# Attention values in float32 column tiles, unsplit scores in two tiles, and token tiles of 256 and 4 x 512

### What does this kernel compute?

```python
# q, k, v: (4 batches, 8 heads, 576, 64) float32; tau = 0.02
scores = q @ k.T / 8
scores = where(scores >= max(scores) - tau, scores, -1e9)
attn = exp(scores - max(scores)); attn /= sum(attn) + 1e-9
x = (attn @ v), heads side by side            # 2304 tokens x 512
h = x @ w_in                                  # 512 -> 2048
y = (h * tanh(softplus(h))) @ w_out           # 2048 -> 512
a = y @ w_gate                                # 512 -> 1536
out = (a * sigmoid(a) * (y @ w_val)) @ w_out2 # 1536 -> 512
```

### What was edited?

Five things. The tiles become 256, 512, 512, 512 and 512 tokens. All values are computed as those of tile 0 were: float32, unsplit, the two heads of a pair in column tiles of 64, from a copy of the transposed attention weights that ScalarE and VectorE make by turns (later tiles) or ScalarE alone (tile 0). Transposes go by pair and block of 128 queries, so a block that holds queries of both heads is turned once. Scores of tiles 0 and 1 are unsplit float32; the later ones stay split. The weights' parts are stored over three tiles (unit number modulo 3), and tiles 1 and 2 load and split again those not yet stored; the first splits' low parts are GpSimd's.

```diff
-TILES = (384, 448, 512, 512, 448)
+TILES = (256, 512, 512, 512, 512)

+def blocks_of(J):
+    return 2 * queries(2 * J) // P
+
+def groups_of(J):
+    n = blocks_of(J)
+    return [range(n)] if n <= 4 else [range((n + 1) // 2), range((n + 1) // 2, n)]
+
+def turns_of(J):
+    turns = []
+    for group in groups_of(J):
+        if len(group) <= 2:
+            turns += [(group, (0, 1)), (group, (2, 3)), (group, (4,))]
+        else:
+            turns += [(group, (key,)) for key in range(KC)]
+    return turns

+def heads_in(C):
+    J, b = CHUNK[C]
+    n = queries(2 * J)
+    return [2 * J + e for e in range(2) if b * P < n * (e + 1) and (b + 1) * P > n * e]

+WHOLE_TILES = 2
+def copied_on_vector(T):
+    return T >= TURN0[ALONE_PAIRS] and T % 2 == 0

+KEEP = 3
 def kept_at(u):
-    return u % 2
-RAW = [G for G in range(2 * UNITS) if G // UNITS <= kept_at(G % UNITS)]
+    return u % KEEP
+RAW = [G for G in range(KEEP * UNITS) if G // UNITS <= kept_at(G % UNITS)]
 def low_on_vector(r):
-    return r % 2 == 1
+    return r % 2 == 1 and r >= W_RING

-        v_raw, _ = sb("v_raw", [P, 2, KC, DH])
-        v_sp, _ = sb("v_sp", [P, 2, KC, P], F32R)
-        p_hi, _ = sb("p_hi", [P, KC, BANK], F32R)
-        p_lo, _ = sb("p_lo", [P, KC - 1, BANK], F32R)
-        moved, _ = sb("moved", [P, BANK])
+        v_f, _ = sb("v_f", [P, SLOTS, KC, DH])
+        p_f, _ = sb("p_f", [P, KC, 2 * BANK])

             def scores(C):
...
+                if 2 * J < WHOLE_HEADS:
                     for half in range(2):
                         rows = slice(half * DH, (half + 1) * DH)
+                        for H in heads_in(C):
+                            q, k = qk_of(H)
+                            left = n * (H % 2)
+                            q0, q1 = max(b * P, left), min((b + 1) * P, left + n)
+                            last = nc.tensor.matmul(s_banks(C)[q0 - b * P:q1 - b * P, half, :], q[rows, q0 - left:q1 - left],
+                                                    k[rows, half * HALF:(half + 1) * HALF], start=True, stop=True)

-            def values(H):
...
-                for c in range(KC - 1):
-                    nc.tensor.matmul(to, v_sp[:, e, c, :], p_hi[:, c, 0:n], start=c == 0, stop=False)
-                    nc.tensor.matmul(to, v_sp[:, e, c, :], p_lo[:, c, 0:n], start=False, stop=False)
-                last = nc.tensor.matmul(to, v_sp[:, e, KC - 1, :], p_hi[:, KC - 1, 0:n], start=False, stop=True)
+            def values(J, part):
...
+                for key in keys:
+                    for e in range(2):
+                        last = nc.tensor.matmul(to[e * DH:(e + 1) * DH, 0:n], v_f[:, (2 * J + e) % SLOTS, key, :],
+                                                p[:, key, e * n:(e + 1) * n], start=key == 0, stop=key == KC - 1)

-            def v_high(H):          # ScalarE
-            def p_high(H, i):       # ScalarE
-            def head_shift(H):      # ScalarE
-            def p_low(H, i):        # VectorE
-            def head_add(H):        # VectorE
-            def v_low(H):           # GpSimd
+            def p_copy(J, i):       # ScalarE or VectorE: one copy of a turn, PSUM to p_f
+            def x_copy(J):          # ScalarE: values of a pair, PSUM to x_raw
```

More of the change, by code:

```diff
@@ L52, in queries @@
     return piece_of(H)[3]
[L55 to L71, removed]
-CHUNK, FIRST, TURN0, USE0 = [], [], [], []
[L75 to L82, removed]
@@ new lines, in turns_of, with uses_of @@
+def turns_of(J):
[6 more added lines that the diff above has]
+    return turns
+ALL_PAIRS = PAIRS * len(PIECES)
+ALONE_PAIRS = PAIRS * (LAST_OF[0] + 1)
+ALONE_HEADS = 2 * ALONE_PAIRS
+def uses_of(J):
+    return len(turns_of(J)) + (J >= ALONE_PAIRS)
+CHUNK, FIRST, TURN0, USE0 = [], [], [], []
+for _J in range(ALL_PAIRS):
+    FIRST.append(len(CHUNK))
+    CHUNK += [(_J, b) for b in range(blocks_of(_J))]
+    TURN0.append((TURN0[-1] + len(turns_of(_J - 1))) if _J else 0)
+    USE0.append((USE0[-1] + uses_of(_J - 1)) if _J else 0)
@@ L104, in woven, with last_turn, last_chunk @@
+FIRST.append(len(CHUNK))
+TURN0.append(TURN0[-1] + len(turns_of(ALL_PAIRS - 1)))
+ALONE_USES = USE0[ALONE_PAIRS]
+def heads_in(C):
+    J, b = CHUNK[C]
+    n = queries(2 * J)
+    return [2 * J + e for e in range(2) if b * P < n * (e + 1) and (b + 1) * P > n * e]
+def last_turn(C):
+    J, b = CHUNK[C]
+    return J, max(i for i, (group, _) in enumerate(turns_of(J)) if b in group)
+def last_chunk(H):
+    return max(C for C in range(FIRST[H // 2], FIRST[H // 2 + 1]) if H in heads_in(C))
 def woven(H):
@@ L106, in woven, with split, parts @@
     return H - ALONE_HEADS
-def turns_before(H):
-    return TURN0[H] - TURN0[ALONE_HEADS]
-USE = [(H, i) for H in range(HEADS * len(PIECES)) for i in range(uses_of(H))]
+USE = [(J, i) for J in range(ALL_PAIRS) for i in range(uses_of(J))]
+WHOLE_TILES = 2
+WHOLE_HEADS = HEADS * (LAST_OF[WHOLE_TILES - 1] + 1)
+def split(H):
+    return H - WHOLE_HEADS
+def parts(J):
+    return KC if J < ALONE_PAIRS else 1
+def copied_on_vector(T):
+    return T >= TURN0[ALONE_PAIRS] and T % 2 == 0
 def x_place(k):
@@ L213, in attention @@
         alone = tile == 0
+        whole = tile < WHOLE_TILES
         near = 0.15 if alone else 0.5
@@ L216, in attention @@
             H = HEADS * a + h
-            if alone:
-                add("SP", 0.8, 2, ("load_qk", H), (("scores", chunks_of(H - SLOTS)[-1]) if H >= SLOTS else None, 0.1))
-                add("SP", 0.8, 2, ("load_v", H), (("values_two", (H - SLOTS) // 2), 0.1))
+            before = H - SLOTS
+            add("SP", 0.8, 2, ("load_v", H), (("values", before // 2, parts(before // 2) - 1) if before >= 0 else None, 0.1))
+            if whole:
+                before = H - SLOTS if alone else H - 2 if woven(H) >= 2 else -1
+                add("SP", 0.8, 2, ("load_qk", H), (("scores", last_chunk(before)) if before >= 0 else None, 0.1))
                 add("ACT", 0.2 + 0.00096 * n, 5, ("q_scaled", H), (("load_qk", H), 2.6))
                 continue
-            q_used = ("scores", chunks_of(H - 2)[-1]) if H - 2 >= ALONE_HEADS else None
-            add("SP", 0.8, 2, ("load_qk", H), (("q_low", H - 2), 0.1), (("k_low", H - 2), 0.1))
-            add("SP", 0.4, 2, ("load_v", H), (("v_low", H - 2), 0.1))
+            used = ("scores", last_chunk(H - 2))
+            q_used = used if split(H) >= 2 else None
+            add("SP", 0.8, 2, ("load_qk", H), (("q_low", H - 2), 0.1), (("k_low", H - 2), 0.1),
+                (used if split(H) < 2 else None, 0.1))
             add("ACT", 0.2 + 0.00084 * SEQ, 5, ("k_high", H), (("load_qk", H), 2.4), (q_used, 0.3))
@@ L241, in attention @@
                     pace = unit_end(UNITS * (tile - 1) + int(PACE * UNITS * (C - first) / (last - first)))
[L242 to L246, removed]
+                ends = []
+                for H in heads_in(C):
+                    ends += [(("q_scaled", H), near), (("q_low", H), near), (("k_low", H), near)]
@@ L247, in attention @@
+                time = (0.6 if alone else 0.7) if whole else 0.53 * len(heads_in(C))
+                add("PE", time, 0 if alone else 1, ("scores", C), (("mask", C - 2), near), (pace, 0.0), *ends)
                 add("DVE", 0.76, 5, ("rowmax", C), (("scores", C), 0.3))
-                add("POOL", 0.28, 0, ("thresh", C), (("rowmax", C), 0.1))
+                add("POOL", 0.3, 0, ("thresh", C), (("rowmax", C), 0.1))
                 add("ACT", 0.74, 1 if alone else 3, ("exp", C), (("rowmax", C), 0.1), (kept, 0.3), table="exp")
@@ new lines, in attention @@
+                add("POOL", 0.22, 0, ("eps", C), (("mask", C), 0.1))
+                add("DVE", 0.15, 1, ("recip", C), (("eps", C), 0.1))
+                add("POOL", 0.75, 1, ("norm", C), (("recip", C), 0.1))
+            before = J - (2 if alone else 1)
+            held = ("values", before, parts(before) - 1) if before >= (0 if alone else ALONE_PAIRS) else None
+            turns = turns_of(J)
+            for i, (group, keys) in enumerate(turns):
+                cols = P * len(group) * len(keys)
+                add("PE", 0.1075 * len(group) * len(keys), 1 if alone else 0, ("tpose", J, i),
+                    (("norm", FIRST[J] + group[-1]), near), (self.x_free(USE0[J] + i), near))
+                on, time = ("DVE", 0.00101) if copied_on_vector(TURN0[J] + i) else ("ACT", 0.00084)
+                add(on, 0.17 + time * cols, 4 if alone else 2, ("p_copy", J, i), (("tpose", J, i), 0.3), (held, 0.3))
@@ new lines, in attention @@
+            if alone:
+                for key in range(KC):
+                    ends = [(("p_copy", J, i), near) for i, (_, keys) in enumerate(turns) if key in keys]
+                    add("PE", 1.1 * (n / 600 + 0.02), 0, ("values", J, key), (("load_v", 2 * J + 1), 3.0),
+                        (("x_low", 0, j - 1), near), *ends)
+                add("ACT", 0.17 + 0.00084 * n, 2, ("x_high", 0, j), (("values", J, KC - 1), 0.3))
```

(136 more changed lines are left out.)

187 lines of the change are left out of this document (52 added, 135 removed).

### What does the profiler show before the change?

One profiled execution on the slowest core, in us unless ns is written; L12 is line 12 of the kernel. 1 busy time (PEld: TensorE's weight loads), 2 busy tenths in 40 slices (PEclk: granted clock), 3 DMA queues, 4 the chain that ended last, 5 costly groups with the idle time before them and its releaser, 6 DMA issues.

```text
span 1150.3 us, 17455 instructions
## 1 busy us (share of the span) xinstructions
PE 1121.1 (97%) x6104; PEld 996.5 (87%) x6104; DVE 577.0 (50%) x1132; ACT 555.3 (48%) x1042; POOL 572.5 (50%) x757
## 2 busy tenths in 40 slices
PE   5889999999999999999999999999999999999998
PEld 3469999999999999888888888888888888999998
DVE  6722899982078877610686776002756551000220
ACT  6756767764565766414555565044544340321220
POOL 5739879873666666614553566045434331320220
PEclk9999999999999999999999999999999999999999
DMA  7517766767876666875554566755544446766663
GB/s 245 161 33 270 232 218 223 230 216 256 271 248 226 214 222 204 269 229 199 185 184 141 192 202 209 224 191 198 173 138 153 149 147 193 226 216 214 217 216 123
DMA packets 90150, 231.70 MB, mean 201 GB/s; under 512 B 10704, under 2 KB 28624, under 8 KB 90064
## 3 DMA queue, kind: packets, MB, share of 16 engines
q1 hardware_dynamic: 89920, 230.60, 61.5%
q10 hardware_dynamic: 144, 0.00, 0.0%
HBM read 190.19 MB, written 40.37 MB: 200 GB/s over the span
## 4 chain that ended last, share of the span: by engine, by line
PE 84%; POOL 6%; DVE 5%; issue 1%; ACT 1%; DMA 1%; SPq 1%; DVEq 0%; ACTq 0%
PE ps_m L635 22%; PE ps_m L637 22%; PE ps_m L636 22%; PE ps_x L701 6%; PE ps_s L671 2%; PE ps_s L670 2%; PE ps_x L725 2%; PE ps_x L724 2%; POOL k_lo L1046 2%; POOL p_t L1068 1%; POOL w_sp L1079 1%; DVE p_t L941 1%; DVE nmax L934 1%; DMA w_raw<-weights 1%; PE ps_s L654 1%
## 5 line engine op out<-in xcount | busy, mean ns | idle before, releaser
L635 PE MATMUL ps_m<-x_hi,w_sp 128*128 128x512 f32 (+2 forms) x800 | 301.6, 377 | 1.8 <-DVE x_lo L977 1.3
L637 PE MATMUL ps_m<-x_hi,w_sp 128*128 128x512 f32 (+2 forms) x800 | 295.8, 370 | 0.0
L636 PE MATMUL ps_m<-x_lo,w_sp 128*128 128x512 f32 (+2 forms) x800 | 295.5, 369 | 0.0
L635 PE MATMUL ps_m<-g_hi,w_sp 128*128 128x448 f32 (+2 forms) x560 | 211.5, 378 | 0.0
L637 PE MATMUL ps_m<-g_hi,w_sp 128*128 128x448 f32 (+2 forms) x560 | 207.1, 370 | 0.0
L636 PE MATMUL ps_m<-g_lo,w_sp 128*128 128x448 f32 (+2 forms) x560 | 207.1, 370 | 0.0
L941 DVE SCALAR_TENSOR_TENSOR p_t<-ps_s,thr,p_t 128x576 f32<-128x576 f32 x144 | 116.1, 815 | 120.8 <-ACT p_t L828 107.2
L635 PEld LDWEIGHTS ps_m<-x_hi,w_sp 128*128 128x128 f32 x800 | 150.3, 188 | 18.2 <-issue 2.7
L637 PEld LDWEIGHTS ps_m<-x_hi,w_sp 128*128 128x128 f32 x800 | 150.2, 188 | 18.1
L636 PEld LDWEIGHTS ps_m<-x_lo,w_sp 128*128 128x128 f32 x800 | 150.5, 188 | 15.3
L1085 POOL TENSOR_TENSOR g_lo<-g_raw,g_hi 128x448 fp32r<-128x448 f32 (+2 forms) x80 | 96.2, 1204 | 98.0 <-ACT g_hi L864 97.5
(11 more groups left out here) (64 smaller groups left out, 1643.0 us busy)
## 6 DMA issues: line engine op xcount, KB each, us to landing
w_sp<-scratch SPq DMA_DIRECT2D x238, 512.0 KB, 3.5
scratch<-w_sp SPq DMA_DIRECT2D x68, 512.0 KB, 4.1
w_raw<-weights SPq DMA_DIRECT2D x102, 256.0 KB, 4.2
k_raw<-kt SPq DMA_DIRECT2D x56, 288.0 KB, 3.7
v_raw<-v SPq DMA_DIRECT2D x56, 160.0 KB, 3.1
k_f<-kt SPq DMA_DIRECT2D x8, 288.0 KB, 4.0
out_t<-o_sb SPq DMA_DIRECT2D x8, 256.0 KB, 4.7
out_t<-o_sb SPq DMA_DIRECT2D x8, 224.0 KB, 3.3
```

What stands on the lines that cost most here:

```text
L635: nc.tensor.matmul(ps, w_h, x_h, start=first, stop=False)
L636: nc.tensor.matmul(ps, w_h, x_l, start=False, stop=False)
L637: return nc.tensor.matmul(ps, w_l, x_h, start=False, stop=last)
```

### How long did it take before?

| what | value |
|---|---|
| time, median of 3 runs | 1150.58 us (1150.02 to 1151.51) |
| the profiled execution's own time | 1152.15 us |
| its span in the profile | 1150.3 us |
| PE (TensorE matmul) busy | 1121.1 us, 97% |
| VectorE busy | 577.0 us, 50% |
| ScalarE busy | 555.3 us, 48% |
| GpSimd busy | 572.5 us, 50% |
| chain that ended last | PE 84%, POOL 6%, DVE 5% |
| HBM read, written | 190.19 MB, 40.37 MB |

### Faster or slower?

Faster: a run takes 0.61% less time than it did.

| | before | after |
|---|---|---|
| time, median | 1150.02 us (7 runs, 1149.51 to 1152.1) | 1143.93 us (7 runs, 1140.97 to 1145.95) |
| ratio, 95% interval | | 0.9939 (0.9924 to 0.9953): 7 us faster |
| span of the profiled execution | 1150.3 us | 1143.3 us |
| PE busy | 1121.1 us | 1115.3 us |
| VectorE, ScalarE, GpSimd busy | 577.0, 555.3, 572.5 us | 492.7, 477.6, 527.3 us |

The forecast was 1136 us, 15 us faster. The direction held, and the gain is half of it: 7 us by the ratio and by the two profiled executions, 6.1 us by the medians alone.

What follows compares the result with a forecast made beforehand. TensorE was taken to bound the kernel nearly everywhere, with slack in the first tile's lone attention. Lone attention -21, products -5, values +8, scores +8 and transposes -5 summed to -15 us: 1136 us, range 1126 to 1147.

Steps and rivals of the forecast that it cites:

- A third of the lone 64.1 us goes, -21 us: First tile's attention running alone, 12.7 to 76.8 us: 24 chunks become 16, values, transposes and scores shrink with them; -21 us.
- Products, -5 us: Dense layers, five tiles of 816 products: recorded lengths sum to 1,841 instead of 1,847 ns a product; -5 us.
- Values, +8 us: Woven values: nine split products a head, 70 us, become column tiles of both heads, 78 us; +8 us.
- Scores, +8 us: Tile 1's 32 unsplit chunks some 23 us, fewer split groups -17 us: +6 us, mixed chunks maybe 2 us more.
- The 2 us set aside for blocks shared by two heads: Part of the scores term: mixed chunks, now four small products a half pair, may add 2 us.
- Transposes outside the lone part, -5 us: Transposes outside the alone part fall from 680 to 640, as shared chunks are turned once; -5 us.
- The other engines are off the path: Vector, scalar and GpSimd work becomes less, without value splits or tile 1 key splits; expected off the path.
- The strongest way to slower: First dense tile: vector engines cannot keep pace, TensorE waits on transposed weights; 20 us lost, 1155 us; slower by over 0.2%: 0.09.

### Why half of the forecast gain came

The change makes the first tile 256 tokens and the others 512, computes the values of a pair of heads in float32 column tiles, turns blocks shared by two heads once, leaves the second tile's scores unsplit and stores the weights over three tiles. The kernel went from 1150.0 to 1143.9 us (ratio 0.9939, 0.9924 to 0.9953).

**The main cause of the measured gain** is that attention which ran alone ends 20.4 us earlier, at 56.4 instead of 76.8 us, while what comes after it grows by only 13.3 us of TensorE time. That it grows so little hangs on the new values. With the new tiles given to the old kernel alone the time was 1193.0 us, 41 us slower: the first tile's 256-column products were used up at 202.6 us with the values of 6 of 16 head pieces done, and 57 us of lone attention followed, at a mean granted clock of 0.76. With the same tiles, split scores in the second tile and weights stored over three tiles, changing the values alone (with their transposes and copies) moved the time from 1192.9 to 1147.4 us. Whether that is because less work has to be hidden or because each head's chain is shorter was not separated. In the whole change the products last until 223.2 us and the next tile starts at 223.3 us. Conversely, everything but the new tiles gave 1147.5 us, 4.4 us faster than before. The two halves don't add: -4.4 and +41 separately, -7 together.

Point by point:

- *A third of the lone 64.1 us goes, -21 us.* The sum was right at 20.4 us; its reason was half right. With the old tiles and the rest of the change the lone part already ended at 69.8 us, so 7.0 us are from the rest and 13.4 us from the shorter tile (the new tiles in the old kernel ended it at 59.4 us, 17.4 us earlier). Which part of the rest gave them was not run; it isn't fewer transposes, as there are 120 in the lone part with the old tiles in both kernels. TensorE's idle time between its first matmul and the first product fell from 16.6 to 12.2 us.
- *Products, -5 us.* This term failed: +2.3 us from start to next start, and +4.5 us once the transposes are counted in full (see below). By width alone the gain is there: products follow each other every 0.1195 us at 256 columns, 0.174 at 384, 0.2025 at 448 and 0.227 at 512, and 816 products of each tile give 842.9 us before and 838.4 us after. The run with the old tiles put back into the changed kernel shows the same 4.5 us: 858.0 against 853.5 us of products. What the term left out is what a product costs beside other work: at the same old tiles the rest of the change made products 9.0 us dearer, 858.0 against 849.0 us. Products next to the unsplit float32 scores and values, which use 64 rows or 64 columns of the array, lose time. In the timeline of after (start, length in us), where the columns are 256 wide:

```profile
106.28 0.28 PE L657 MATMUL ps_m<-g_hi,w_sp 128*128 128x256 f32 x1
106.40 0.82 PE L721 MATMUL ps_x<-ident,p_t 128*128 128x128 f32 x6
106.98 0.36 PE L655 MATMUL ps_m<-g_hi,w_sp 128*128 128x256 f32 x1
107.18 0.28 PE L656 MATMUL ps_m<-g_lo,w_sp 128*128 128x256 f32 x1
107.30 0.28 PE L657 MATMUL ps_m<-g_hi,w_sp 128*128 128x256 f32 x1
...
108.36 0.28 PE L657 MATMUL ps_m<-g_hi,w_sp 128*128 128x256 f32 x1
108.57 0.76 PE L683 MATMUL ps_s<-k_raw,q_raw 64*128 64x288 f32 x4
109.26 0.39 PE L655 MATMUL ps_m<-g_hi,w_sp 128*128 128x256 f32 x1
109.48 0.28 PE L656 MATMUL ps_m<-g_lo,w_sp 128*128 128x256 f32 x1
...
109.96 0.28 PE L657 MATMUL ps_m<-g_hi,w_sp 128*128 128x256 f32 x1
110.17 0.76 PE L744 MATMUL ps_x<-p_f,v_f 128*64 128x320 f32 x4
```

  From start to next start, the first product after unsplit scores or float32 values takes 0.22 us instead of 0.12; behind split scores it is 0.12 us as ever (0.117, mean of 19 in the old kernel with the new tiles). The last product ahead of unsplit scores or values takes 0.21 us, ahead of transposes 0.12. The kernel before had neither cost behind its lone attention; new are 42 entries from products into such work at 0.09 us and 37 returns at 0.105 us, together about 8 us. The first product after transposes takes 0.20 us too, but that is no cost of the change of kind: from the last transpose to it there are only 0.028 us instead of 0.109, as the lines above show (six transposes and the product, 106.40 to 107.18, are 6 x 0.109 + 0.12 us). It was so before the change, here with two transposes and a product of 384 columns:

```profile
232.44 0.38 PE L701 MATMUL ps_x<-ident,p_t 128*128 128x128 f32 x2
232.58 0.42 PE L635 MATMUL ps_m<-x_hi,w_sp 128*128 128x384 f32 x1
232.84 0.33 PE L636 MATMUL ps_m<-x_lo,w_sp 128*128 128x384 f32 x1
```
- *The clock.* At the start of the second tile the changed kernel stops for 3.3 us, and then eight products take 3.5 us instead of 1.8, most of them at a granted clock of 0.50, the 1.2 GHz level: 1.7 us more. The stretches (us, then PE, PEld, DVE, ACT, POOL busy, granted clock, DMA share, GB/s) and the first products:

```profile
230.00:232.00 2.00, 0.02 (x1) 0.00 (x0) 0.71 (x2) 1.53 (x3) 1.52 (x2) 1.00 0.75 278
232.00:234.00 2.00, 0.66 (x2) 0.59 (x3) 1.45 (x4) 1.99 (x4) 0.98 (x3) 0.84 0.90 317
234.00:236.00 2.00, 2.00 (x6) 1.53 (x5) 0.69 (x1) 1.25 (x3) 1.40 (x2) 0.50 0.29 110
```

```profile
233.34 0.74 PE L655 MATMUL ps_m<-x_hi,w_sp 128*128 128x512 f32 x1 [3.32 <-ACT g_raw L867]
233.88 0.63 PE L656 MATMUL ps_m<-x_lo,w_sp 128*128 128x512 f32 x1
234.31 0.63 PE L657 MATMUL ps_m<-x_hi,w_sp 128*128 128x512 f32 x1
```

  ScalarE has to empty the first products' bank, and ahead of that it splits weights that arrived late (it waited 5.9 us for one load) and loads a table for 1.3 us:

```profile
222.84 0.63 ACT L892 ACTIVATE w_sp<-w_raw 128x512 fp32r<-128x512 f32 x1 [5.86 <-DMA w_raw<-weights]
...
230.55 0.74 ACT L842 ACTIVATE p_t<-ps_s,nmax 128x576 f32<-128x576 f32 x1 [0.45 <-DVE nmax L937]
231.31 1.28 ACT L867 ACT_TABLE_LOAD   x1
```

  With the weights stored over two tiles again the stop was 4.0 us, and with the old tiles 3.6 us, so it needs neither the storing over three tiles nor the new tiles. The kernel before has no such stop; which of the other parts of the change brings it stays open.
- *Values, +8 us.* Measured +3.5 us. The mechanism was right and its size too large: the float32 values outside the lone part take 73.3 us in all, for which 78 had been set down, and the old ones 69.8 us, as forecast. The unit price held: five key groups of a pair at 384 queries take 3.45 us in the changed kernel too, 0.69 us each. Inside such a run the groups start 0.646 us apart, and 4 x 384 columns at 2.4 GHz are 0.64 us. The Trainium skill, "FP8 and Floating Point Precision", section TensorE Precision Notes, has true float32 as four passes through the array; this trace agrees, with 0.646 us.
- *Scores, +8 us.* Measured +3.1 us, and +5.0 us with the transposes counted in full. The 2 us set aside for blocks shared by two heads were not needed: such a block's eight recorded small matmuls took 0.64 us, an ordinary block's four 0.69 us. They follow here in the timeline of after:

```profile
103.51 0.71 PE L683 MATMUL ps_s<-k_raw,q_raw 64*64 64x288 f32 x8
104.15 0.98 PE L721 MATMUL ps_x<-ident,p_t 128*128 128x128 f32 x7
```

- *Transposes outside the lone part, -5 us.* From start to next start there is no gain: 63.0 us for 640, 61.8 us for 680. But in the old kernel 161 runs of transposes end ahead of split work and in the new one 109, and the last transpose of such a run leaves 0.08 us of its time in the slot behind it. Counted in full they are 74.8 and 71.8 us, so TensorE was relieved of 3.0 us: 40 transposes at 0.109 us are 4.4 us, and 18 places where transposes now meet unsplit scores or values take about 1.3 us back. Eighty transposes issued on top of the changed kernel's cost 4.5 us in time, though 8.0 us in the timelines. They are paid nearly in full under the third tile's products (3.7 us for 40), and mostly absorbed under the first tile's (0.8 us for 40, idle time falling by 2.2 us), where TensorE also waits for the other engines. That a transpose saved there is worth as little follows by argument and wasn't run.
- *The other engines are off the path.* Right for the changed kernel over most of its length, but not under the first tile's products: with the second tile's scores split again TensorE idled 7.3 instead of 3.7 us there, the last pair's values came 15 us later, and the kernel took some 2.6 us more (uncertain by about 2 us). The strongest way to slower, that the attention of 512 tokens might not fit over 256-column products, was the right worry for this tile cut; with the old values it made the kernel 41 us slower than before, where 5 us slower had been named as the end.

In sum, the woven part and the last tile should have grown by 6 us and grew by 13.3. With the transposes counted in full, products were 9.5 us, transposes 2 us and idle time 3.3 us worse than forecast, scores 3 us and values 4.5 us better. The largest miss is the cost of products beside float32 work on part of the array, which the sum put at nothing; that the total still came within 8 us owes something to the two terms that were set too high.

### What carries over to other kernels?

When work of one stage is hidden under products of another, a shorter host stage is safe only if the hidden work ends before the host's products do: count what is finished when they run out, as VectorE's busy share looked much the same (86 and 89 of 100 us) in a kernel that fitted and one that took 45 us more. Price alternating kinds of matmul by visits as well as by columns: here float32 matmuls on half the array's rows or columns cost their neighbours 0.09 to 0.10 us each way, and full-size transposes nothing. When a change of kind moves time from one slot into the next, as with the last transpose of a run, sum the whole run with its neighbour before calling a kind dear or cheap. Try parts of a change alone and together: here they gave -4.4, +41 and -7 us.

### What did the runs show of the hardware that was not expected?

- Split (float32r) products, each with a 128 x 128 weight tile of its own, follow each other at their width over 2.4 GHz plus 13 to 16 ns: 0.1195, 0.174, 0.2025 and 0.227 us for 256, 384, 448 and 512 columns. The Trainium skill, "TensorE: Matmul & The Clock Gate", section "Wait — 56ns, not 53.3ns?", has width over 2.4 GHz plus about 2.5 ns for back-to-back matmuls, 215.7 ns at 512 columns. For these products the measurement decides; an estimate from that figure and the widths above puts the difference at some 45 us over the 4,080 products.
- Next to float32 matmuls on 64-row or 64-column tiles, the last float32r product ahead takes 0.09 to 0.10 us more from start to next start and the first one behind 0.10 to 0.11 us more. The visit itself has such a fixed part too: one block's scores take 0.69 us, two blocks' in one visit 1.17 us (113.49 to 114.66 us in the changed kernel).
- Float32 transposes of 128 x 128 start 0.109 us apart. The product behind the last one starts after 0.028 us and then takes 0.08 to 0.09 us more, so a run of transposes costs 0.11 us each (0.111 and 0.112 us over 113 and 89 runs before and after) and its ends nothing.
- Four float32 products on quarter tiles (64 x 64) finish in the time of two on half tiles: 0.64 against 0.69 us.
